# The second block's down product as seven block products, and the searches for the largest entries of the third and fourth weight on VectorE in pairs 8 to 11

**Profiler page.** The page is one execution under the profiler, slowest core; times in us unless marked ns, Lnnn a source line. Parts: engine busy times, 40 slices in busy tenths (PEclk is TensorE's granted clock), DMA queues, the critical chain, the costliest instruction groups (busy, mean ns, idle before and its releaser), DMA issues.

```text
span 574.9 us, 10752 instructions
## 1 busy us (share of the span) xinstructions
PE 567.6 (99%) x4042; PEld 392.6 (68%) x4042; DVE 350.7 (61%) x608; ACT 245.5 (43%) x480; POOL 167.1 (29%) x157
## 2 busy tenths in 40 slices
PE   9999999999999999999999999999999999999997
PEld 5899987665666666666666666666666666666663
DVE  2446899799776776647869576975265533422223
ACT  1245657646763233324456454543232433232231
POOL 2657982375510011021295212620004300000000
PEclk9999999999999999999999999999999999999999
DMA  7999892000157346630235422132000223200001
GB/s 248 355 355 362 305 336 69 2 19 1 20 91 201 113 135 140 146 110 3 74 91 139 119 75 75 38 73 56 1 2 1 55 49 100 74 2 1 0 1 74
DMA packets 78948, 59.08 MB, mean 103 GB/s; under 512 B 39466, under 2 KB 65202, under 8 KB 78260
## 3 DMA queue, kind: packets, MB, share of 16 engines
q1 hardware_dynamic: 76548, 53.64, 32.6%
q10 hardware_dynamic: 1872, 3.21, 1.5%
q0 software_dynamic: 480, 1.57, 0.9%
HBM read 42.94 MB, written 6.30 MB: 86 GB/s over the span
## 4 chain that ended last, share of the span: by engine, by line
PE 84%; DVE 11%; POOL 2%; issue 2%; ACT 1%; DVEq 0%; ACTq 0%; POOLq 0%
PE bank L708 36%; PE bank L688 33%; PE bank L487 3%; PE bank L457 2%; PE bank L498 2%; DVE arena L1380 2%; PE bank L564 2%; DVE arena L1216 1%; PE bank L508 1%; DVE arena L1218 1%; PE bank L470 1%; PE bank L632 1%; DVE arena L1225 1%; DVE arena L1345 1%; DVE arena L1311 1%
## 5 line engine op out<-in xcount | busy, mean ns | idle before, releaser
L708 PE MATMUL bank<-arena 128*128 128x512 f16 x1152 | 287.2, 379 | 0.3
L688 PE MATMUL bank<-arena 128*128 128x256 f16 x2016 | 259.2, 273 | 0.5 <-DVE arena L1218 0.4
L688 PEld LDWEIGHTS bank<-arena 128*128 128x128 f16 x2016 | 196.4, 98 | 75.4 <-DVE arena L1424 1.5
L708 PEld LDWEIGHTS bank<-arena 128*128 128x128 f16 x1152 | 112.4, 98 | 86.9 <-issue 0.8
L1380 DVE SCALAR_TENSOR_TENSOR arena<-arena 128x512 f16<-128x512 f32 x96 | 72.8, 759 | 58.8 <-ACT arena L970 58.6
L970 ACT ACTIVATE arena<-arena 128x512 f16<-128x512 f32 x96 | 60.4, 629 | 103.7 <-DVE arena L1424 98.0
L1418 DVE SCALAR_TENSOR_TENSOR arena<-bank,arena 128x256 f32<-128x256 f32 x48 | 20.2, 420 | 66.5 <-PE bank L688 66.4
L1612 POOL TENSOR_TENSOR arena<-arena 128x512 f32<-128x512 f32 x12 | 18.6, 1575 | 90.0 <-DVE arena L1345 90.0
L1592 POOL TENSOR_TENSOR arena<-arena 128x256 f32<-128x256 f32 x16 | 16.5, 1031 | 83.3 <-DMA arena<-w 64.5
L1024 ACT ACTIVATE arena<-bank 128x256 f32<-128x256 f32 x48 | 18.3, 381 | 49.2 <-PE bank L688 49.2
L1357 DVE TENSOR_TENSOR arena<-arena 128x512 f16<-128x512 f32 x42 | 33.4, 804 | 9.5 <-ACT arena L947 9.3
(11 more groups left out here) (112 smaller groups left out, 527.0 us busy)
## 6 DMA issues: line engine op xcount, KB each, us to landing
arena<-w SPq DMA_DIRECT2D x48, 256.0 KB, 4.3
arena<-w SPq DMA_DIRECT2D x24, 512.0 KB, 4.5
arena<-attn SPq DMA_DIRECT2D x15, 512.0 KB, 5.9
arena<-attn SPq DMA_DIRECT2D x4, 1024.0 KB, 9.9
out<-arena SPq DMA_DIRECT2D x12, 256.0 KB, 2.1
x_near<-arena ACTq DMA_DIRECT2D x6, 256.0 KB, 6.5
x_far<-arena ACTq DMA_DIRECT2D x6, 256.0 KB, 5.7
arena<-c SPq DMA_DIRECT2D x1, 1153.5 KB, 9.0
```

What stands on the lines that cost most here:

```text
L688: last = nc.tensor.matmul(bank_, wst[:, i, wx, w, kt, :], xs[s % 2][:, x, ux, :, kt, :], start=not started and k == 0, stop=k == 5, skip_g ...
L708: last = nc.tensor.matmul(ops[t][:], hT[n % 2][:, half, hx, t * P:(t + 1) * P], wdn[:, i, wx, half * DM:(half + 1) * DM], start=first and ...
```

**Old kernel.**

| quantity | value |
|---|---|
| median of 3 runs (lowest to highest) | 575.7 us (575.41 to 576.83) |
| span of the profiled execution | 574.9 us |
| TensorE busy | 567.6 us (99%) |
| VectorE, ScalarE, GpSimd busy | 350.7, 245.5, 167.1 us |
| chain that ended last | TensorE 84%, VectorE 11%, GpSimd 2% |
| granted TensorE clock, 110 to 575 us | 1.00 |
| VectorE busy in 150 to 190, 190 to 230, 310 to 350, 350 to 390, 470 to 510 us | 29.5, 26.5, 27.7, 31.7, 14.9 us |

**Task.**

```python
# attention with decay (B 2, H 8, S 768, D 64) gives x (2, 768, 512); then block 1 and block 2:
def _moe_ref(x, w_ch1, w_ch2):            # block 1
    mixed = np.real(fft(fft(x, axis=1), axis=2))
    u = x + mixed
    un = (u - mean(u)) / np.sqrt(var(u) + 1e-06)
    return u + np.maximum(un @ w_ch1, 0.0) @ w_ch2       # 512 -> 2048 -> 512

def _moe2_ref(x, g_ln, w_ch1, w_ch2):     # block 2, the third and fourth weight
    xn = (x - mean(x)) / np.sqrt(var(x) + 1e-06) * g_ln
    return x + np.maximum(xn @ w_ch1, 0.0) @ w_ch2
```

**Patch.** In the second block (pairs 24 to 47) the down product is made as seven block products too: quarters of the hidden chunk pair (128 features by 256 tokens) by 128 by 256 blocks of the fourth weight, each in two tiles of 128 tokens and three passes of 256 columns, accumulated over a stage in seven banks. Hence all rounds of the up product share one bank, which ScalarE copies to memory after each round. VectorE and GpSimd make the sums of hidden blocks, which are split, and at the end of a stage the seven banks are combined into the output. The fourth weight's blocks are summed on GpSimd, split in pairs 13 to 20, written to a buffer in DRAM and read back for each pair; the third weight is split in pairs 22 to 29. The searches of all 16 chunks are made in pairs 8 to 11, four in each, and the scales follow in pair 12. The diff, cut to its core:

```diff
+W_EXP = (12, 14, 12, 12, -1)
 H_SCALE = 2.0 ** -(UN_EXP + 9 + W_EXP[0] + 1 - 15)
 OUT_SCALE = 2.0 ** (9 + W_EXP[0] + 1 - 15)
...
 PITCH = 256
 LN_STEPS = 7
...
+SEVEN = PAIR * GROUPS
+TOPS = PAIR + 4
+LARGEST = {8: ((0,), (1,), (2, 3)), 9: ((4,), (5,), (6, 7)), 10: ((8,), (9,), (10, 11)), 11: ((12,), (13,), (14, 15))}
+W4_CHUNK = dict(zip(range(13, 21), range(SLOTS)))
+W3_CHUNK = dict(zip(range(22, 30), range(SLOTS)))
...
+Q4, Q1, Q5, Q7, Q6, Q2, Q3 = range(7)
+T1W, T3W, T2W, T4W, B21W, B22W, B11W = range(7)
...
+            def share(n, q, k):
+                m, s, i = n - SEVEN, *divmod(n, PAIR)
+                if k == 0:
+                    if q == Q4:
+                        pe.wait_ge(fold_in[m % 4], 32 + 16 * (m // 4 + 1))
+                    pe.wait_ge(bl_done, 4 * m + SHARE_PART[q])
+                    if n == SEVEN and q < Q7:
+                        pe.wait_ge((z11_out, z12_out, z21_out)[q], SEVEN)
+                    elif n == SEVEN:
+                        pe.wait_ge(res_done, NT * (GROUPS - 1) + q - Q7 + 1)
+                    elif i == 0 and q == Q1:
+                        pe.wait_ge(qa_out, s - GROUPS)
+                    elif i == 0:
+                        pe.wait_ge(qv_out, 6 * (s - GROUPS - 1) + {Q4: 1, Q5: 2, Q6: 3, Q7: 4, Q2: 5, Q3: 6}[q])
+                t, k = divmod(k, 3)
+                hx, wx = ((0, 0), (0, 1), (1, 0))[k]
+                block_ = (h_zz[:, hx, HT:], h_zz[:, hx, 0:HT], h_s13[:, hx, 0:HT], h_s13[:, hx, HT:], h_s2[:, hx, :],
+                          h_zs4[:, hx, 0:HT], h_zs4[:, hx, HT:])[q]
+                last = nc.tensor.matmul(acc[q][:, HT * t:HT * t + HT], block_[:, P * t:P * t + P],
+                                        wd2[:, m % 4, wx, SHARE_W[q], :], start=i == 0 and t == 0 and k == 0,
+                                        stop=i == PAIR - 1 and k == 2, skip_group_check=True)
+                if t == 1 and k == 2:
...
+            def shares(n, run):
+                if n == SEVEN or n == SEVEN + 1 and run == 0:
+                    run += 4 * (n - SEVEN)
+                    for j in range(PLAIN_RUNS[run], PLAIN_RUNS[run + 1]):
+                        down(SEVEN - 1, 1 - j // 12, j // 3 % NT, (j % 3,))
+                    return
+                for j in range(SHARE_RUNS[run], SHARE_RUNS[run + 1]):
+                    if j < 12:
+                        share(n - 2, Q2 + j // 6, j % 6)
+                    else:
+                        share(n - 1, j // 6 - 2, j % 6)
+            def pair_of_seven(n):
+                m = n - SEVEN
+                a, b = both[:, 0:HT], both[:, HT:TOK]
+                if m == 0:
+                    pe.wait_ge(wall_done, 5)
+                if m > 0:
+                    pe.wait_ge(copy_out, 5 * m)
+                product(n, a, A11, B11, False, None)
+                product(n, b, S3, T3, True, round_done)
+                shares(n, 0)
+                pe.wait_ge(copy_out, 5 * m + 1)
+                product(n, a, S2, T2, True, None)
+                product(n, b, A22, T4, True, round_done)
+                shares(n, 1)
+                pe.wait_ge(copy_out, 5 * m + 2)
+                product(n, a, S1, T1, True, None)
+                product(n, b, A12, B21, True, round_done)
+                shares(n, 2)
+                pe.wait_ge(copy_out, 5 * m + 4)
...
+            def seven_hi(c):
+                act.wait_ge(wsc_ready, 4)
+                act.wait_ge(sum4_done, 3 * c + 3)
+                if c > 0:
+                    act.wait_ge(w4_out, 16 * c)
+                to = spread4[:, 0, :, :].rearrange("p b n -> p (b n)")
+                nc.scalar.activation(to[:, 0:1024], sum4[c % 2], ACT.Copy, scale=wscale[:, 3:4]).then_inc(wh_done[3], 1)
+                nc.scalar.activation(to[:, 1024:], raw4[c % 2][:, 0:768], ACT.Copy,
+                                     scale=wscale[:, 3:4]).then_inc(wh_done[3], 1)
...
+            def block_hi(n, g):
+                m = n - SEVEN
+                act.wait_ge((s_done, s_done, s_done, zq_done)[g], (4 * m + 1, 4 * m + 3, 4 * m + 4, 3 * m + 3)[g])
+                if m == 0:
+                    act.wait_ge((g2_done, g2_done, o_done, o_done)[g],
+                                (((PAIR - 1) * GROUPS,) * 2 + (NT * (GROUPS - 1) + 1, NT * GROUPS))[g])
+                else:
+                    act.wait_ge(share_done, 7 * m + (-5, -3, -2, 0)[g])
+                hi, frm = ((h_zz, zz), (h_s13, s13), (h_s2, s2), (h_zs4, zs4))[g]
+                nc.scalar.activation(hi[:, 0, :], frm, ACT.Relu if g == 0 else ACT.Copy).then_inc(bh_done, 1)
...
+            def pair_of_seven(n):
+                m, s, i = n - SEVEN, *divmod(n, PAIR)
+                prep = s + 1 if s + 1 < STAGES else None
+                act.wait_ge(round_done, 4 * m + 1)
+                if m == 0:
+                    act.wait_ge(z11_out, SEVEN)
+                    act.wait_ge(z21_out, SEVEN)
+                else:
+                    act.wait_ge(s_done, 4 * m - 3)
+                nc.scalar.activation(c1, both[:], ACT.Copy, scale=H_SCALE2).then_inc(copy_out, 1)
+                if m > 0:
+                    block_hi(n - 1, 2)
+                    block_hi(n - 1, 3)
+                if prep is not None and i == (0 if s == GROUPS else 2):
+                    deviation(prep)
+                act.wait_ge(round_done, 4 * m + 2)
+                if m == 0:
+                    act.wait_ge(z22_out, SEVEN)
+                    act.wait_ge(hl_done, 2 * SEVEN - 2)
+                else:
+                    act.wait_ge(zq_done, 3 * m)
+                    act.wait_ge(s_done, 4 * m)
+                nc.scalar.activation(c2, both[:], ACT.Copy, scale=H_SCALE2).then_inc(copy_out, 1)
+                if n in W3_CHUNK:
+                    up_hi(1, W3_CHUNK[n], (0,))
+                act.wait_ge(zq_done, 3 * m + 1)
+                nc.scalar.activation(c2[:, 0:HT], c2[:, 0:HT], ACT.Relu).then_inc(copy_out, 1)
+                if prep is not None:
+                    for k in X_HI[0].get(i, ()):
+                        x_hi(prep, k)
+                act.wait_ge(round_done, 4 * m + 3)
+                if m > 0:
+                    act.wait_ge(bl_done, 4 * m - 3)
+                nc.scalar.activation(zz, both[:], ACT.Copy, scale=H_SCALE2).then_inc(copy_out, 1)
+                if n in W3_CHUNK:
+                    up_hi(1, W3_CHUNK[n], (1,))
+                if i == 0 and s > GROUPS:
+                    first_sum(s - 1)
+                if prep is not None:
+                    for k in X_HI[1].get(i, ()):
+                        x_hi(prep, k)
+                act.wait_ge(round_done, 4 * m + 4)
+                if m == 0:
+                    act.wait_ge(hl_done, 2 * SEVEN)
+                else:
+                    act.wait_ge(bl_done, 4 * m)
+                nc.scalar.activation(zs4[:, 0:HT], both[:, 0:HT], ACT.Relu, scale=H_SCALE2).then_inc(copy_out, 1)
+                block_hi(n, 0)
+                block_hi(n, 1)
...
+                for j in LARGEST.get(n, ((),) * 3)[0]:
+                    largest(2 + j // SLOTS, j % SLOTS)
...
+            def block_lo(n, g):
+                m = n - SEVEN
+                dve.wait_ge(bh_done, 4 * m + g + 1)
+                to, frm = ((h_zz, zz), (h_s13, s13), (h_s2, s2), (h_zs4, zs4))[g]
+                if g == 0:
+                    nc.vector.scalar_tensor_tensor(to[:, 1, :], frm, 0.0, to[:, 0, :], ALU.max,
+                                                   ALU.subtract).then_inc(bl_done, 1)
+                else:
+                    nc.vector.tensor_tensor(to[:, 1, :], frm, to[:, 0, :], ALU.subtract).then_inc(bl_done, 1)
+            def block_sums(n):
+                m = n - SEVEN
+                dve.wait_ge(copy_out, 5 * m + 4)
+                dve.wait_ge(zq_done, 3 * m + 2)
+                other = bass.AP(c1.tensor, c1.offset + HT, [c1.ap[0], [-HT, 2], [1, HT]])
+                nc.vector.tensor_tensor(tiles2(zz), tiles2(zz), other, ALU.add).then_inc(s_done, 1)
+                dve.wait_ge(s_done, 4 * m + 1)
+                if m == 0:
+                    dve.wait_ge(hl_done, 2 * SEVEN)
+                r21, z22, z11 = c2[:, 0:HT], zz[:, 0:HT], zz[:, HT:TOK]
+                nc.vector.scalar_tensor_tensor(s13[:, 0:HT], z11, 0.0, r21, ALU.max, ALU.add).then_inc(s_done, 1)
+                nc.vector.scalar_tensor_tensor(s13[:, HT:TOK], z22, 0.0, r21, ALU.max, ALU.subtract).then_inc(s_done, 1)
+                dve.wait_ge(s_done, 4 * m + 2)
+                nc.vector.scalar_tensor_tensor(s2, z22, 0.0, s13[:, 0:HT], ALU.max, ALU.subtract).then_inc(s_done, 1)
...
+            def add_product(s, q, quarters):
+                dve.wait_ge(share_done, 7 * (PAIR * (s - GROUPS + 1) - 1) + q + 1)
+                for i, j in quarters:
+                    u = quarter(s, i, j)
+                    last = nc.vector.scalar_tensor_tensor(u, tiles2(acc[q][:]), osc[:, 1:2], u, ALU.mult, ALU.add)
+                last.then_inc(qv_out, 1)
+            def middle_sums(s):
```

(144 more changed lines are left out.)

363 lines of the change are left out of this document (238 added, 125 removed).

**After the run.** The edit cost 2.8% of the run time.

The kernel became slower: 592.08 us (median of 4 runs, 591.15 to 592.81) against 575.56 us of the kernel before measured beside it, a ratio of 1.0285 with a 95% interval of 1.0269 to 1.0302. The profiled execution spans 591.0 us, 16.1 us more than before.

A forecast was written before the change was run, and what follows sets the result against it. TensorE was taken to bound the kernel where the change acts, at 9.77 us a pair. The terms 575.7 - 14.7 - 0.7 + 0.8 + 2 + 1.5 gave about 564.5 us; predicted 564.0 us, range 560 to 571.

The forecast's parts named there:

- The step that failed: Searches, splits and sums added on VectorE and GpSimd: claimed to lie beside TensorE's path, at some 4 us in all.
- the tail: After the last matmuls: one 512-element addition instead of three (2.07 us) ends the kernel, returning 0.5 to 1 us.
- What TensorE saves: Second block's 24 pairs: 42 narrow matmuls replace 24 wide ones, removing 0.61 us a pair, 14.7 us in all.
- The searches: Pairs 8 to 11: four searches each instead of two, some 8.9 us of VectorE work in 9.77; cost 0.5 to 1 us.
- pair 25: Also carries the first block's last residuals; needs over 11 us of VectorE in 9.2 us, so 2 us lost.
- late copies and turned inputs: Stage ends: copies that come late and turned inputs the next stage waits for cost another 1 to 2 us.
- each copy of a round: Seven-product pairs: ScalarE's 0.63 us copy runs during about 1.2 us of down matmuls, with some 0.5 us to spare.
- VectorE at 8.1 us: Seven-product pairs: VectorE has about 5 us of splits and sums, 3.1 us more where a third-weight chunk is split.
- The way to slower: ScalarE waits for GpSimd's 1.03 us additions; TensorE stands 0.9 us in 24 pairs, about 582 us; chance of slower 0.06.

**Why the prediction was wrong.**

The time was forecast at 564.0 us (its terms add up to 564.6 us), in a range of 560 to 571 us, and was 592.1 us. The step that failed is the added work of VectorE and GpSimd: the forecast let it lie beside TensorE's path, at some 4 us in all, by comparing each engine's total with the length of a pair. The waits and splits in its place cost 26 us, and the tail, which was to give 0.7 us back, cost 5.1 us.

**The main cause.** In the pairs that search or split a weight or prepare a stage, VectorE and GpSimd finish too late what TensorE needs next, and TensorE stands. With four pieces of their work cut to a small part (the searches, the third and the fourth weight's low parts, GpSimd's block sums of the third weight, with two scalings of rows moved behind what ScalarE waits for) the kernel took 573.5 us, 0.3% less than the kernel before beside it; with all of the work it is 2.85% slower. The busy time of VectorE rose from 350.7 to 440.3 us and that of GpSimd from 167.1 to 275.6 us, while TensorE's fell from 567.6 to 558.6 us.

That accounts for 18 of 31 us. Had TensorE's saving of 14.4 us stood alone, the kernel would have taken about 561 us (an estimate, 575.6 less 14.4), 31 us less than it did. The profile with the four cuts places what is left, 13.7 us: 5.1 us are the tail, 6.4 us lie in pairs 32 to 47, where waits at stage ends for turned inputs are the longest, and 2.2 us in pairs 8 to 31; no run took these apart. Nor do the cuts tell added work from old: the kernel before also searches, and splits the third weight.

**What TensorE saves.** The forecast took 0.61 us a pair, 14.7 us in all, off the path. That step held: an undisturbed pair takes 9.17 instead of 9.77 us, 14.4 us in 24 pairs. In the second half of the block most pairs ran at that pace.

**The searches.** The forecast allowed 0.5 to 1 us, as 8.9 us of VectorE work fit into a pair of 9.77 us. It cost 3.8 us: with the searches cut to 64 columns the pairs 9 to 12 took 39.9 instead of 43.7 us. The forecast of the load was near, 8.7 and 9.2 us in pairs 10 and 11, but 10.2 us in pair 9, which also adds residuals. Busy time below the length of a pair was the wrong measure. The work stands in a queue: a sum that TensorE needs in the same pair stood behind a search (1.0 us in pair 9), and the scales in pair 12 needed the last search laid in pair 11, which ended 4 us into pair 12, so that TensorE waited 2.2 us.

**The step that was left out.** The forecast said nothing of the fourth weight's split. It had been one operation of about 1.4 us a chunk, laid in the pairs 20 to 29; now its seven blocks are split in the pairs 13 to 20, where each chunk takes 3.0 us of VectorE (1.67 and 1.37 us) beside GpSimd's sums. Pairs 13 to 23 lost 4.5 us, and with those splits cut short pairs 16 to 21 took 59.5 instead of 64.4 us, 4.9 us less.

**The seven-product pairs.** The forecast allowed 2 us for pair 25 and 1 to 2 us for late copies and turned inputs. Measured against 9.17 us a pair, 16.8 us were lost, 11.6 us of it in pairs 24 to 31. Pair 25 came out near, 2.3 us for 11.5 us of VectorE's time, though it fell to 9.8 us when GpSimd's block sums were cut; the allowance for all the rest failed. The forecast gave each copy of a round some 0.5 us to spare, added VectorE's durations as they stood in the kernel before, and did not follow the order of GpSimd's queue. It put VectorE at 8.1 us in a pair that splits a chunk of the third weight; over pairs 25 to 28 it was busy 9.75 us a pair, more than the 9.17 us of an undisturbed one. In the same pairs GpSimd makes four block sums of the third weight (4.3 us) and, in pair 28, two scalings of rows (3.5 us) ahead of the sum that ScalarE's relu needs; the relu stands ahead of the copy of the third round, and TensorE may not write the bank before that copy. In pair 28 ScalarE stood 5.2 us for it, TensorE 4.1 us. The two causes work through each other. With GpSimd's block sums cut and the scalings moved, pairs 25 to 28 took 37.9 instead of 46.6 us, but two of VectorE's sums grew from 0.4 to 1.4 and 1.5 us beside the moved scalings, two later pairs lost more than 1 us each, and the kernel took 587.2 us. With VectorE's low parts of the third weight cut and GpSimd's order kept, pairs 25 to 28 took 39.3 us and the kernel 584.2 us.

**The way to slower** had been named, with about 582 us: ScalarE waiting for GpSimd and TensorE standing 0.9 us in each of 24 pairs. The link was the right one, but the waits are not spread. They lie in the pairs that also prepare a weight or the next stage, a few of 1 to 4 us, and the first block and the tail lose as well. It got a chance of 0.06.

**The tail.** The forecast returned 0.5 to 1 us. It costs 5.1 us: TensorE has 54 narrow matmuls left behind the last pair (5.9 us) and not 24 wide ones (5.2 us), and the output then ends 7.6 us behind the last matmul instead of 3.4 us. The forecast took three additions for work behind the last matmul. In the kernel before, that matmul ends at 571.50 us and not at 569.6 us, and three of the four additions begin before it:

```profile
564.86 6.64 PE L708 MATMUL bank<-arena 128*128 128x512 f16 x30
569.60 2.73 DVE L1388 SCALAR_TENSOR_TENSOR arena<-bank,arena 128x512 f32<-128x512 f32 x4 [2.68 <-PE bank L708]
```

The timeline of the kernel after:

```profile
576.35 7.09 PE L888 MATMUL bank<-arena 128*128 128x256 f16 x62
...
583.74 2.74 DVE L1860 TENSOR_TENSOR arena<-arena 128x512 f32<-128x512 f32 x2
586.41 0.74 DVE L1790 SCALAR_TENSOR_TENSOR arena<-bank,arena 128x512 f32<-128x512 f32 x1
586.51 1.80 SPq L496 DMA_DIRECT2D out<-arena  x4
```

Two additions in memory stand ahead of the last update and take 1.4 us each, where VectorE's sum of 512 columns with no GpSimd beside it took 0.69 us at 575.32 us; GpSimd makes two additions at the same time, in 2.93 us. The forecast counted the last update and not the chain of sums that joins seven banks. This is read from the trace; no run took it apart.

**The clock.** The forecast had no fall of the clock in it. After the wait of 4.1 us in pair 28 the granted clock was 0.75 and 0.68 in the next two stretches of 3 us, and pairs 28 and 29 together lost 6.0 us for a wait of 4.1 us. After the wait of 2.2 us in pair 12 it stayed at 1.00 in this profile, and fell in three of the four other profiles of this study with the same wait, where the pair took 14.5 to 14.6 instead of 12.9 us; behind the wait of 4.1 us it fell in all four profiles that had one. The Trainium skill, page "TensorE: Matmul & The Clock Gate", section "What's actually happening", says that "the default state is throttled, and activity releases the throttle"; a fall to half speed behind a wait, and its return, agree with that.

**What to carry to other kernels.**

When TensorE is the bottleneck and an edit saves its time by work on other engines, walk through one crowded period in the order of every queue, and ask for each operation that TensorE needs what stands ahead of it on its engine; a share of busy time below one says little. Price operations that will run beside another engine's by rows where both were busy. What a faster form needs once at the start and the end (splits, scales, joining of banks) is to be summed apart, since it falls into few pairs and stands there in full.

**What was not expected of the hardware.**

VectorE and GpSimd slowed each other when both worked on memory. In the kernel after, VectorE's low part of 512 columns (two inputs) took 0.68 us beside a still GpSimd and up to 1.76 us beside a working one, mostly 1.21 us, and GpSimd's scaling of 512 columns 1.26 us beside a still VectorE and 1.50 to 2.24 us where VectorE worked all through it. With two scalings moved behind the middle parts, VectorE's sum of 256 columns took 0.41 us alone and 1.38 and 1.49 us beside them. The search, with one input, took 1.20 to 1.22 us in all 19 cases, though only three of them ran almost wholly beside a working GpSimd. The Trainium skill, page "SBUF — State Buffer", section "SBUF: two separate sides", describes a shared port pair of the two engines as an exclusive lock, taken by a VectorE operation with two inputs in memory (against a GpSimd operation that reads memory) or by a GpSimd operation, whichever starts first, for the whole instruction. By that rule a 256-column sum waits at most for the scaling in progress; it took 0.97 and 1.08 us longer than alone, less than the 1.27 us of a scaling, which agrees.

A wait of TensorE can cost more than its length. Five profiles have the wait of 2.2 us in pair 12; in three of them the granted clock fell behind it (in one, 0.68 and 0.75 in two stretches of 3 us) and the pair took 1.6 to 1.7 us more than in the two where it stayed at 1.00. The length of the wait does not settle it alone: a wait of 2.8 us in pair 40 of the kernel with all four cuts left the clock at 1.00, and one of 1.7 us in pair 32, with the fourth weight's low parts cut, was followed by a stretch of 3 us at 0.55.
